# Stores of a pass one unit later, gate points moved into first layers, and loads and splits spread, in a fused attention and expert kernel

## The diff under test

A pass's stores are issued in the third unit of the following pass, where they were in the second. Two gate points move inside the first layers of units 2 and 3, and the turn of the logits is done in two halves, the first inside the first layer of unit 1. In the mixed stretches the loads of k and of q become events of their own with other places and thresholds, and for the first stretch the loads of v and the splits are placed apart.

```diff
@@ -303,15 +303,19 @@
                 if j % 2 and j // 2 < PIECES:
                     ev.append(("w", j // 2))
                 if j == 4:
-                    ev.append(("qk", 0))
+                    ev += [("k", 0), ("q", 0)]
+                if j == STEPS - 1:
+                    ev.append(("v", KC))
                 if j >= STEPS:
                     ev.append(("split", 1, 0, j - STEPS))
             return ev
 
-        FIRST_AFTER = (3, 4, 7, 9, 12)
+        FIRST_AFTER = (3, 5, 7, 9, 12)
         SLOT_AFTER = (1, 4, 7, 9, 12, 15, 17, 20, 23, 25, 28, 31, 33, 36, 39, 41, 44, 47, 49, 52, 55, 57, 60)
         SPLIT_AFTER = ((5, 6, 8, 13), (16, 21, 22, 24), (29, 30, 32, 37), (45, 46, 53, 54))
-        QK_AFTER = (14, 25, 38, 56)
+        FIRST_SPLITS = ((8, 10, 13, 14), (18, 21, 22, 24))
+        K_AFTER = (9, 23, 31, 47)
+        Q_AFTER = (14, 25, 38, 56)
 
         def window_events(b):
 
@@ -323,19 +327,24 @@
                     groups[n - 1], groups[n] = groups[n], groups[n - 1]
             if b == 1:
                 after[0] += [("slot", 0, SLOTS - 1)] + [("split", 1, 0, r) for r in (2, 3)]
-                after[1].append(("qk", 1))
+                after[1].append(("k", 1))
+                after[4].append(("q", 1))
+                after[6].append(("v", 1))
+            elif with_attention:
+                after[0] += [("v", 0), ("v", 1)]
             if with_attention:
-                after[0] += [("v", 0), ("v", 1)]
                 for j in range(SLOTS):
                     n = FIRST_AFTER[j] if b == 1 and j < QT else SLOT_AFTER[j]
                     after[n] += [("slot", b, j)] + v_after(j)
                 for c in range(1, KC + 1):
                     next_b, next_c = (b, c) if c < KC else (b + 1, 0)
-                    if pair_number(next_b, next_c) + 1 < (B - 1) * KC:
-                        after[QK_AFTER[c - 1]].append(("qk", pair_number(next_b, next_c) + 1))
+                    splits = FIRST_SPLITS[c - 1] if b == 1 and c <= 2 else SPLIT_AFTER[c - 1]
                     for r in range(SPLITS):
                         if next_b < B:
-                            after[SPLIT_AFTER[c - 1][r]].append(("split", next_b, next_c, r))
+                            after[splits[r]].append(("split", next_b, next_c, r))
+                    if pair_number(next_b, next_c) + 1 < (B - 1) * KC:
+                        after[max(K_AFTER[c - 1], splits[2] + 1)].append(("k", pair_number(next_b, next_c) + 1))
+                        after[max(Q_AFTER[c - 1], splits[3] + 1)].append(("q", pair_number(next_b, next_c) + 1))
             else:
 
                 for i in range(4):
@@ -370,7 +379,8 @@
 
         LAST_Y = B * NB1 * KC
 
-        GATE_TILES = ((0, 1), (0, 4), (1, 0), (1, 3), (1, 5), (2, 1), (2, 4), (3, 0), (3, 3))
+        INSIDE = -1
+        GATE_TILES = ((0, 1), (0, 4), (2, INSIDE), (1, 1), (1, 4), (3, INSIDE), (2, 1), (2, 4), (3, 0))
 
         TURN_TILES = {t: t + 2 for t in range(len(XPARTS) - 2)}
 
@@ -424,20 +434,19 @@
             def stretch(events, b, n0, u0, last):
 
                 for what, *a in events:
-                    if what == "qk":
-                        number = a[0]
-                        if number:
-                            sp.wait_ge(qk_lo, number * SPLITS)
-                        load_twice(KC + number, k_twice, kf, k_in)
-                        load_twice(KC + number, q_twice, qf, q_in)
+                    if what == "k":
+                        if a[0]:
+                            sp.wait_ge(qk_lo, a[0] * SPLITS - 1)
+                        load_twice(KC + a[0], k_twice, kf, k_in)
+                    if what == "q":
+                        if a[0]:
+                            sp.wait_ge(qk_lo, a[0] * SPLITS)
+                        load_twice(KC + a[0], q_twice, qf, q_in)
                     if what == "v":
-                        c = a[0]
-                        if plain(b) and c < 2:
-                            continue
-                        if not plain(b) or c >= 2:
-
-                            wait_alone(sp, pv_done, b * STEPS + (c - 1) * QT)
-                        load_v(b * KC + c, c)
+                        pair = b * KC + a[0]
+                        if pair >= 2:
+                            wait_alone(sp, pv_done, (pair - 1) * QT)
+                            load_v(pair, pair)
                     if what == "w":
 
                         i = a[0] + 2
@@ -499,7 +508,7 @@
                     first_weights(V, 0, s)
                     if V:
                         second_weights(V - 1, 0 if s else E - 1, (s - 1) % UE)
-                    if p and s == 1:
+                    if p and s == 2:
                         outputs(p - 1, 0, 3)
                         outputs(p - 1, 3, 3)
                 with sp.Fori(1, E) as e:
@@ -816,6 +825,10 @@
                 product(at7, r, S3, T3, True)
                 formed(3)
                 product(at5, r, S1, T1, True)
+                gate_sum(gate_step(V, INSIDE))
+                if isinstance(V, int) and V == 1:
+                    pe.wait_ge(lg_out, 2)
+                    gate_turn(0)
                 formed(4)
                 pe.wait_ge(p1_out, V + 1)
                 product(at1, r, A12, B21, False)
@@ -841,13 +854,16 @@
                             done = pe.matmul(z_ps[t % 3][:, :], x[:, c, at], w[r][:, c, :],
                                              start=(c == 0 and x is ghf and w is fh), stop=(c == 1 and x is glf))
                     done.then_inc(z_done, 1)
-                    k = gate_step(V, t)
-                    if k == 0:
-                        pe.wait_ge(diag_done, 1)
-                        pe.matmul(gate_ps[:, 0:P], ones[:, :], diag[:, :], start=True, stop=True).then_inc(max_done, 1)
-                    elif k is not None:
-                        pe.wait_ge(cs_ready, k)
-                        pe.matmul(gate_ps[:, 0:E], ones[:, :], col[:, 0, :], start=True, stop=True).then_inc(cs_done, 1)
+                    gate_sum(gate_step(V, t))
+
+            def gate_sum(k):
+
+                if k == 0:
+                    pe.wait_ge(diag_done, 1)
+                    pe.matmul(gate_ps[:, 0:P], ones[:, :], diag[:, :], start=True, stop=True).then_inc(max_done, 1)
+                elif k is not None:
+                    pe.wait_ge(cs_ready, k)
+                    pe.matmul(gate_ps[:, 0:E], ones[:, :], col[:, 0, :], start=True, stop=True).then_inc(cs_done, 1)
 
             def gate_logits():
 
@@ -859,22 +875,19 @@
                                              yacc[:, b, kc, h * BH:(h + 1) * BH], start=(kc == 0), stop=(kc == KC - 1))
                     done.then_inc(lg_done, 1)
 
-            def gate_turn():
-
-                pe.wait_ge(lg_out, 2)
+            def gate_turn(odd):
+
                 lgf = lgs[:, :, :].rearrange("p h n -> p (h n)")
                 tiles = gate_ps[:, 0:NT * E].rearrange("p (b t e) -> p b t e", b=2, e=E)
                 some = ident[:, :].rearrange("p (b o e) -> p o b e", b=2, o=2)
                 half = P // 2
-                for odd in range(2):
-                    for c in range(FULL):
-                        at = c * P + odd * half
-                        pe.matmul(tiles[:, :, c + odd * (FULL + 1), :], lgf[:, at:at + P], some[:, odd, :, 0:E],
-                                  start=True, stop=True)
-                    at = (S - half) * (1 - odd)
-                    done = pe.matmul(tiles[odd * half:(odd + 1) * half, :, FULL, :], lgf[:, at:at + half],
-                                     some[:, odd, :, 0:E], start=True, stop=True)
-                done.then_inc(gate_done, 1)
+                for c in range(FULL):
+                    at = c * P + odd * half
+                    pe.matmul(tiles[:, :, c + odd * (FULL + 1), :], lgf[:, at:at + P], some[:, odd, :, 0:E],
+                              start=True, stop=True)
+                at = (S - half) * (1 - odd)
+                pe.matmul(tiles[odd * half:(odd + 1) * half, :, FULL, :], lgf[:, at:at + half],
+                          some[:, odd, :, 0:E], start=True, stop=True).then_inc(gate_done, 1)
 
             def step(p, e, s):
 
@@ -883,7 +896,7 @@
                 if not (turn and p == PASSES - 1):
                     hidden(V + 1, (s + 1) % UE, p + 1 if turn else p, turn)
                 if isinstance(V, int) and V == 0:
-                    gate_turn()
+                    gate_turn(1)
                 tokens(V, s)
 
             pe.wait_ge(ones_ready, 1)
@@ -1242,12 +1255,20 @@
 
             def gate_begin():
 
-                dve.wait_ge(gate_done, 1)
+                dve.wait_ge(gate_done, 2)
                 logits = gate_ps[:, 0:NT * E].rearrange("p (t e) -> p t e", e=E)
                 link(dve.tensor_copy(gate[:, :, :], logits))
                 link(dve.tensor_reduce(out=rmax[:, 0:1], in_=gate[:, :, :].rearrange("p t e -> p (t e)"),
                                        axis=AX.X, op=ALU.max))
```

(16 more changed lines are left out.)

## The computation

```python
def attention(q, k, v):                       # 4 batches, 8 heads, 576 tokens, 64
    scores = q @ k^T / 8, plus a slope per head times -distance; only the last 128 positions
    return softmax(scores) @ v
x = attention heads side by side               # 2304 tokens x 512
x = relu(x @ w_in) ** 2 @ w_out                # 512 -> 2048 -> 512
logits = x @ w_gate                            # 8 experts
P = exp(logits - logits.max())
for _ in range(8):
    P /= P.sum(1, keepdims=True) + 1e-09
    P /= P.sum(0, keepdims=True) + 1e-09
    P *= N / E
for e in range(8):
    out += P[:, e:e+1] * (relu(x @ w1[e]) @ w2[e])     # 512 -> 1024 -> 512
```

## Where the time went without the edit

| what | value |
|---|---|
| time, median of 3 runs | 2078.08 us (2075.85 to 2079.07) |
| the profiled execution | 2078.35 us, its span 2076.6 us |
| TensorE busy | 2045.4 us, 98% |
| VectorE, GpSimd, ScalarE busy | 62%, 61%, 39% |
| mean granted TensorE clock | 0.996 |
| share of TensorE in the chain that ended last | 93% |

### Profiler output for the unedited kernel

One profiled execution on the slowest core, in us unless ns is written; L12 is line 12 of the kernel. 1 busy time (PEld: TensorE's weight loads), 2 busy tenths in 40 slices (PEclk: granted clock), 3 DMA queues, 4 the chain that ended last, 5 costly groups with the idle time before them and its releaser, 6 DMA issues.

```text
span 2076.6 us, 35904 instructions
## 1 busy us (share of the span) xinstructions
PE 2045.4 (98%) x11846; PEld 1864.5 (90%) x11846; DVE 1292.0 (62%) x2686; ACT 811.8 (39%) x1607; POOL 1266.0 (61%) x1773
## 2 busy tenths in 40 slices
PE   7999999999999999999999999999999999999999
PEld 4899999999989999899888999999987899899998
DVE  7776766756486655655665565565565556556555
ACT  7665666645324323333332332332342233233231
POOL 5333334346466666667767666666866766766663
PEclk9999999999999999999999999999999999999999
DMA  5443434322212222222222221222222222222221
GB/s 143 122 116 101 113 97 117 97 67 82 67 52 71 71 61 70 71 62 69 71 92 62 71 71 61 71 71 62 70 72 85 68 71 68 63 71 70 61 71 61
DMA packets 178081, 161.46 MB, mean 78 GB/s; under 512 B 28992, under 2 KB 127808, under 8 KB 177984
## 3 DMA queue, kind: packets, MB, share of 16 engines
q1 hardware_dynamic: 177696, 159.93, 27.0%
q10 hardware_dynamic: 288, 0.30, 0.0%
HBM read 155.47 MB, written 4.72 MB: 77 GB/s over the span
## 4 chain that ended last, share of the span: by engine, by line
PE 93%; DVE 2%; POOL 1%; DMA 1%; ACT 1%; SPq 1%; issue 0%; DVEq 0%; POOLq 0%; ACTq 0%
PE bank L841 38%; PE bank L791 33%; PE bank L735 9%; PE bank L728 9%; PE bank L719 2%; PE bank L704 1%; PE bank L693 1%; POOL wl L552 1%; POOL xw L575 1%; DVE prob L1143 0%; DMA stage<-in_moe_w_in_dram 0%; DMA ew<-in_moe_w_dram 0%; ACT prob L921 0%; PE bank L689 0%; DVE prob L1116 0%
## 5 line engine op out<-in xcount | busy, mean ns | idle before, releaser
L624 POOL TENSOR_TENSOR el<-ew,eh 128x256 fp32r<-128x256 f32 x672 | 471.9, 738 | 296.4 <-ACT eh L906 296.4
L1304 DVE SCALAR_TENSOR_TENSOR z_sb<-bank,gate,z_sb 128x512 f32<-128x512 f32 x540 | 404.1, 749 | 251.8 <-PE bank L841 251.8
L841 PE MATMUL bank<-fh,gh 128*128 128x512 f32 x1152 | 452.4, 393 | 10.3 <-DVE z_sb L1300 10.3
L841 PE MATMUL bank<-fh,gl 128*128 128x512 f32 x1152 | 452.6, 393 | 0.0
L841 PE MATMUL bank<-fl,gh 128*128 128x512 f32 x1152 | 452.3, 393 | 0.0
L791 PE MATMUL bank<-xh,el 128*128 128x384 f32 x1344 | 450.2, 335 | 0.0
L791 PE MATMUL bank<-xh,eh 128*128 128x384 f32 x1344 | 450.1, 335 | 0.0
L791 PE MATMUL bank<-xl,eh 128*128 128x384 f32 x1344 | 449.6, 335 | 0.0
L552 POOL TENSOR_TENSOR wl<-stage,wh 128x256 fp32r<-128x256 f32 x256 | 198.9, 797 | 296.3 <-ACT wh L906 295.5
L634 POOL TENSOR_TENSOR fl<-fw,fh 128x256 fp32r<-128x256 f32 x384 | 276.9, 752 | 136.7 <-ACT fh L906 136.5
L906 ACT ACTIVATE p<-bank 128x384 f32<-128x384 f32 x96 | 47.3, 492 | 673.6 <-PE bank L791 673.6
(11 more groups left out here) (112 smaller groups left out, 2918.5 us busy)
## 6 DMA issues: line engine op xcount, KB each, us to landing
fw<-in_moe_w_dram SPq DMA_DIRECT2D x96, 512.0 KB, 3.7
ew<-in_moe_w_dram SPq DMA_DIRECT2D x96, 256.0 KB, 2.8
stage<-in_moe_w_in_dram SPq DMA_DIRECT2D x64, 256.0 KB, 2.9
stage<-in_moe_w_out_dram SPq DMA_DIRECT2D x64, 256.0 KB, 2.7
a<-in_moe_w_dram SPq DMA_DIRECT2D x96, 128.0 KB, 2.6
ew<-in_moe_w_dram SPq DMA_DIRECT2D x96, 128.0 KB, 2.8
acc<-in_k_dram SPq DMA_DIRECT2D x24, 288.0 KB, 4.5
acc<-in_q_dram SPq DMA_DIRECT2D x24, 288.0 KB, 5.6
```

The costliest lines, as they stand in the source:

```text
L624: last = pool.tensor_tensor(el[r][:, a, :, :], ew[r][:, a, :, :], f(eh[r][:, a, :, :]), ALU.subtract)
L841: done = pe.matmul(z_ps[t % 3][:, :], x[:, c, at], w[r][:, c, :], start=(c == 0 and x is ghf and w is fh), stop=(c == 1 and x is glf))
L1304: dve.scalar_tensor_tensor(out=z, in0=ps, scalar=weight, in1=z, op0=ALU.mult, op1=ALU.add).then_inc(z_free, 1)
```

## Forecast, written ahead of the run

TensorE was taken to bound the kernel almost everywhere, so only its idle or slowly clocked time could be won back. Gains of 14.8 + 0.5 + 1.7 = 17.0 us gave 2061.1 us, range 2056.5 to 2067.5.

## Measured

New time over old: 0.9906, so faster.

| | before | after |
|---|---|---|
| median | 2078.11 us (2075.85 to 2079.07) | 2057.89 us (2057.50 to 2060.13) |
| profiled execution | 2078.35 us, span 2076.6 | 2060.13 us, span 2058.4 |
| TensorE busy | 2045.4 us | 2040.2 us |
| mean granted clock | 0.996 | 0.998 |

The ratio after to before is 0.9906, 95% interval 0.9889 to 0.9924: the kernel is 20.2 us faster by the medians, 18.2 us between the two profiled spans.

A forecast was written before the change was run, and what follows sets the result against it.

The forecast's parts named there:

- The turns: At the two pass turns, storing one unit later lets the weight load go ahead; both gaps close, 2 x (5.1 + 2.3) = 14.8 us.
- The slow clock behind a gap: Behind each pass-turn gap, 18 matmuls take 6.57 us where 36 took 8.51 before it: another 2.3 us to the lower clock.
- The gate: Splitting the logits' turn spares at most 1.7 us of low clock; TensorE idles 0.85 us near 600; booked gain 0.5 us.
- the third gate point: In the step of V=2, about 2.9 us more for VectorE; 1 us of new waiting in each of two steps.
- The first mixed stretch: Scores wait 2.3 us for VectorE, which had stood behind splits fed by late loads; booked gain 1.7 us.
- The way it could have gone the other way: Stores delay the following unit's loads as much, gaps move by a unit, gate points add 3 us stalls with slow clock: 2084 us.

## Review

### Why the prediction was right, and which of its terms were too small

**The main cause.** The kernel became 20.2 us faster, and 15.9 of them, by the traces, come from the two pass turns. Moving only the stores of a finished pass one unit later, in the kernel before, took the time from 2079.36 to 2063.29 us and gave the whole of the turns. Before, SyncE, whose queue is in order, waited at a turn for the last tile of the finished pass to store it; the first-layer weights of the new pass's third unit stood behind it. They were issued 17.1 us after the start of the new pass's first layer, where they can be issued after 7.4, and landed 6.3 us behind the last tile. The rest moved with them: GpSimd's sums, ScalarE's rounding of them, behind that in ScalarE's order the activations of the second unit, and behind those VectorE, which forms their low parts before it adds the tiles that TensorE had already finished. The kernel has three PSUM banks for tiles; with three tiles of the first unit (18 matmuls) waiting to be added, TensorE stood for 5.1 us at each turn. The wait is the larger part of the cost. With SyncE's wait kept in its old place and the stores moved far behind it, TensorE still stood for 3.4 and 4.1 us, and the two turns cost 11.3 us more than in the changed kernel; with the wait kept and the stores moving beside the late load they cost 14.4; as it was before, 15.9.

The Trainium skill, "DMA: Bandwidth & Descriptors", section "Anatomy of one DMA — SWDGE (gpsimd) path", says that a wait on a semaphore happens at the issuing sequencer and that the DMA engines only consume what is queued. The kernel with SyncE's wait kept and the stores moved far behind it agrees, for SyncE's queue: nothing moved for the wait, and the load behind it was issued at 1068.49 us, right behind the last tile at 1068.40.

**The turns, forecast at 14.8 us, measured at 15.9.** The forecast was a gap of 5.1 us and 2.3 us of slow clock behind it at each turn, both gone once the weight load goes ahead of the store. The mechanism was right: the load went as soon as the new pass's first layer was done, and no gap was left at either turn. The turns were worth 7.9 and 8.1 us, not 7.4 each.

**The slow clock behind a gap, forecast at 2.3 us.** It was real, and it is most of what the turns gave above the forecast. Before, in the stretch from 1090 to 1092 us the granted clock was 0.50, the lower of the two levels, 1.2 GHz of 2.4, after 5.1 us in which TensorE stood still; the 18 matmuls behind the gap took 6.57 us at the first turn and 7.05 at the second, against 4.11 at full clock, so 2.5 and 2.9 us. The forecast had compared them with half of the 8.51 us of the 36 matmuls in front of the turn, which elsewhere take 8.20. Behind the 3.4 us gap of the kernel that kept only the wait the same 18 took 5.97 us. The Trainium skill, "TensorE: Matmul & The Clock Gate", section "Part 1: The HAM clock gate", says that the gate has two levels, half and full rate; the stretches of 0.50 and 1.00 agree.

**The gate, booked at 0.5 us, measured at 1.6.** The forecast booked a gain of at most 1.7 us of slow clock and a wait of 0.85 us, against 1 us of new waiting in each of two steps for a third gate point (a part of the gate's normalization on VectorE) in the step of unit 2. The slow clock was read rightly: the turn of the logits as 20 small matmuls in one row was followed by it, and cut in two it was not. The next 12 matmuls took 2.99 us instead of 4.55, and with only the halves joined again 4.55. What failed is the price of the third gate point: TensorE waited 0.2 us in each of two steps. The gate point was moved, not added: the step that got it became 0.8 us longer, with VectorE busy 15.7 us of 16.9 where it was 13.8 of 16.1, and the step behind, which lost one, 0.3 us shorter, with VectorE busy 11.6 of 15.7. The step in front of both, where the wait of 0.85 us had been, became 0.5 us shorter. The three sum to nothing, as the kernel with only the halves joined again showed too: it took 88.6 us from the first layer of unit 0 to the tiles of unit 4, and the kernel before 88.4. So the halves gave all of the 1.6 us, and the gate points neither helped nor hurt.

**The first mixed stretch, booked at 1.7 us, measured at 3.4.** This is the stretch where attention and the feed-forward block begin to overlap; the forecast was that most of a wait of 2.3 us for the scores goes, which VectorE caused behind splits fed by late loads. The cause was named rightly: ScalarE, in order, stood 2.2 us at a split of k and 2.6 us at a weight piece that had not landed, VectorE behind it, and the scores behind both. With the loads and splits of attention put back as they were, the wait of 2.3 us returned, the time was 2063.14 us and ScalarE stood 2.6 and 2.4 us. The term was too small because the 2.3 us at the scores were discounted to 1.7, and because the waits behind them were left out: in the first 32 us of the block TensorE stood for 2.8 us before and not at all after. At the end of these 32 us nearly all of the 3.4 us were won, so that 0.6 of them are not idle time; where they come from stays open.

**The way it could have gone the other way did not come.** That was: the stores, now beside the loads of the following unit, delay those as much as before, and new gate points stall TensorE for 3 us. The stores do move beside loads of the third unit, but no wait of TensorE follows, and the units behind the turn take 15.5 us each, as elsewhere. The longest stall at a gate point was 0.2 us.

**The sum.** 17.0 us were forecast and 20.2 measured, near the fast end of the range. All three terms were too small: by 1.1 us at the turns, 1.1 at the gate and 1.7 in the mixed stretch. In the traces they sum to 20.9 us, while the two profiled spans differ by 18.2: in the profiled execution of the changed kernel the stretch of attention alone was 2.7 us longer, with the clock at 0.50 from 25 to 30 us.

### What to carry to other kernels

In an in-order queue that both loads and stores, look at what stands behind each wait: a store that waits for the newest result holds back loads that could go now. Put it behind the loads of the next unit, which was far enough here, and don't judge by bytes alone, since in these traces the wait cost 11.3 us and the traffic 3.1 more. Price a gap of TensorE with the slow clock behind it, and keep runs of tiny matmuls short by placing them between long ones. When work moves from one step of a busy engine to another, count what the one step gains and the other loses: here the two nearly cancelled, with the engine 92% busy in the fuller step.

### What the runs showed of the hardware that had not been expected

A run of 20 small matmuls (0.80 us for eight of them, 2.4 us in all), with no idle time, is followed by some 3 us at the lower clock; two runs of ten, 3.3 us apart, are not. This held in all the profiled executions of this case: the three with the 20 in one row took 4.55 us for the next 12 matmuls, the five with two runs of ten 2.99 or 3.00.

The slow clock behind a gap has no fixed price: behind six gaps of TensorE at the pass turns, 3.4 to 5.4 us long, the same 18 matmuls took 5.75 to 7.05 us where they take 4.11 at full clock, and not in the order of the gaps.

And the clock can fall in a part of the program that the change does not aim at, in one execution and not in another. In attention alone, where TensorE waits often, it was 0.50 for 5 us in the profiled execution after and 1.00 throughout in that of before, and in three of the six other kernels it fell to 0.66 or 0.73 in a stretch of 5 us there. So two profiles can differ by 2.7 us that say nothing on the change.
